# Splitting the attention matmuls of a fused attention and two-MLP kernel from fp32 into float32r high and low parts

## The edit

The score and PV matmuls take float32r operands, each split into a high part, written by ScalarE, and a low part, the rest, which VectorE subtracts; three matmuls (high x high, high x low, low x high) stand in place of each one. The score scale and the 1/8 of the pooling move into the split of k and v. The v weights are padded to 128 columns, with zeros in the other head's half, so that both heads' PV products accumulate into all 128 output partitions: six matmuls, where there were two with 64 columns of weights.

```diff
         q_raw = sb("q_raw", [QT, 2, NJ, 2, D])
-        q_t = sb("q_t", [P, HALF])
+        q_hl = sb("q_hl", [P, 2, HALF], F32R)
         probs = sb("probs", [QT, 2, GRP * SP_])
         stat = sb("stat", [QT, 2, 4, GRP])
-        p_t = sb("p_t", [SP_, 2, HALF])
+        pT_hl = sb("pT_hl", [SP_, 2, 2, HALF], F32R)
         xo_hl = sb("xo_hl", [P, 2, 2, HALF], F32R)
         kv_raw = sb("kv_raw", [SP_, 2, 2, POOL * D])
         k_sum = sb("k_sum", [SP_, 2, D])
-        v_sum = sb("v_sum", [SP_, 2, 2, D])
-
-        k_bd = sb("k_bd", [P, 2 * SP_])
+        v_sum = sb("v_sum", [SP_, 2, D])
+
+        k_bd = sb("k_bd", [P, 2, 2 * SP_], F32R)
+        v_pad = sb("v_pad", [SP_, 2, 2 * P], F32R)
...
+        def v_heads(hl):
+
+            return v_pad[:, hl, :].rearrange("n (x d) -> n x d", d=D)[:, 0:4:3, :]
...
-            nc.gpsimd.memset(k_bd[:], 0.0).then_inc(zeroed, 1)
-            pool.wait_ge(zeroed, 3)
+            nc.gpsimd.memset(k_bd[:].bitcast(F32), 0.0).then_inc(zeroed, 1)
+            nc.gpsimd.memset(v_pad[:].bitcast(F32), 0.0).then_inc(zeroed, 1)
+            pool.wait_ge(zeroed, 4)
...
-                if which == 0 and (hp or not first_batch(b)):
-                    pool.wait_ge(k_turned, b.times(KD, hp))
-                if which == 1 and (hp >= 2 or not first_batch(b)):
-                    pool.wait_ge(pv_ready, b.times(NU, 2 * (hp - 1)))
-                nc.gpsimd.tensor_tensor(k_sum[:] if which == 0 else v_sum[:, hp % 2], raw[:, :, 0:D],
-                                        raw[:, :, D:2 * D], ALU.add).then_inc(kv_pooled, 1)
+                if hp or not first_batch(b):
+
+                    pool.wait_ge((k_turned, v_split)[which], b.times(KD, hp))
...
-                    nc.scalar.copy(q_t[:], q_bank(b, w)[:, 0:HALF]).then_inc(q_copied, 1)
+                    nc.scalar.copy(q_hl[:, 0, :], q_bank(b, w)[:, 0:HALF]).then_inc(q_hi_done, 1)
...
-                        nc.scalar.copy(k_bd[a * D:(a + 1) * D, a * SP_:(a + 1) * SP_],
-                                       k_columns(b, w // 2)[a * D:(a + 1) * D, :]).then_inc(k_copied, 1)
+                        nc.scalar.mul(k_bd[a * D:(a + 1) * D, 0, a * SP_:(a + 1) * SP_],
+                                      k_columns(b, w // 2)[a * D:(a + 1) * D, :],
+                                      SCORE_SCALE).then_inc(k_hi_done, 1)
...
-                    nc.scalar.activation(probs[:, u % 2, :], probs[:, u % 2, :], ACT.Exp,
-                                         scale=SCORE_SCALE).then_inc(exp_done, 1)
+                    nc.scalar.activation(probs[:, u % 2, :], probs[:, u % 2, :], ACT.Exp).then_inc(exp_done, 1)
...
-                    nc.scalar.copy(p_t[:], prob_banks(b)[0:SP_, :, 0:HALF]).then_inc(p_copied, 1)
+                    nc.scalar.copy(pT_hl[:, 0, :, :], prob_banks(b)[0:SP_, :, 0:HALF]).then_inc(p_hi_done, 1)
+                if r == 2 and u % 2 == 1:
+                    act.wait_ge(kv_pooled, kv_count(b, 1, u // 2))
+                    nc.scalar.mul(v_heads(0), v_sum[:], 1.0 / POOL).then_inc(v_hi_done, 1)
...
+                w = q_unit(b, s)
+                if w is not None:
+                    dve.wait_ge(q_hi_done, b.times(NU, w + 1))
+                    if w % 2 == 0:
+                        dve.wait_ge(k_hi_done, b.times(2 * KD, w + 2))
+                    nc.vector.tensor_tensor(q_hl[:, 1, :], q_bank(b, w)[:, 0:HALF], q_hl[:, 0, :].bitcast(F32),
+                                            ALU.subtract).then_inc(q_split, 1)
+                if w is not None and w % 2 == 0:
+                    for a in range(2):
+                        block_at = slice(a * D, (a + 1) * D), slice(a * SP_, (a + 1) * SP_)
+                        low = nc.vector.scalar_tensor_tensor(
+                            out=k_bd[block_at[0], 1, block_at[1]], in0=k_columns(b, w // 2)[block_at[0], :],
+                            scalar=SCORE_SCALE, in1=k_bd[block_at[0], 0, block_at[1]].bitcast(F32),
+                            op0=ALU.mult, op1=ALU.subtract)
+                    low.then_inc(k_split, 1)
...
+                if (r == 2 and 1 <= u < NU) or s == SLOTS - 2:
+                    w = u - 1
+                    dve.wait_ge(p_hi_done, b.times(NU, w + 1))
+                    nc.vector.tensor_tensor(pT_hl[:, 1, :, :], prob_banks(b)[0:SP_, :, 0:HALF],
+                                            pT_hl[:, 0, :, :].bitcast(F32), ALU.subtract).then_inc(p_split, 1)
+                if r == 2 and u % 2 == 1:
+                    dve.wait_ge(v_hi_done, b.times(KD, u // 2 + 1))
+                    nc.vector.scalar_tensor_tensor(
+                        out=v_heads(1), in0=v_sum[:], scalar=1.0 / POOL,
+                        in1=v_heads(0).bitcast(F32), op0=ALU.mult, op1=ALU.subtract).then_inc(v_split, 1)
                 if r == 2 and u < NU:
...
-                    nc.vector.tensor_scalar(stat[:, u % 2, 2, :], stat[:, u % 2, 1, :], EPS, float(POOL),
-                                            ALU.add, ALU.mult).then_inc(eps_done, 1)
+                    nc.vector.tensor_scalar(stat[:, u % 2, 2, :], stat[:, u % 2, 1, :], EPS, None,
+                                            ALU.add).then_inc(eps_done, 1)
...
-                    pe.wait_ge(q_copied, b.times(NU, u + 1))
-                    pe.wait_ge(k_copied, b.times(2 * KD, 2 * (u // 2 + 1)))
+                    pe.wait_ge(q_split, b.times(NU, u + 1))
+                    pe.wait_ge(k_split, b.times(KD, u // 2 + 1))
...
                     for j in range(NJ):
-                        mm = nc.tensor.matmul(score_bank(b, u)[0:QT, j * 2 * SP_:(j + 1) * 2 * SP_],
-                                              q_t[:, j * QT:(j + 1) * QT], k_bd[:], start=True, stop=True)
+                        for n, (left, right) in enumerate(((0, 0), (0, 1), (1, 0))):
+                            mm = nc.tensor.matmul(score_bank(b, u)[0:QT, j * 2 * SP_:(j + 1) * 2 * SP_],
+                                                  q_hl[:, left, j * QT:(j + 1) * QT],
+                                                  k_bd[:, right, :], start=(n == 0), stop=(n == 2))
                     mm.then_inc(scores_ready, 1)
...
-                        pe.wait_ge(p_copied, b.times(NU, max(w - 1, 0)))
+                        pe.wait_ge(p_split, b.times(NU, max(w - 1, 0)))
...
-                    pe.wait_ge(p_copied, b.times(NU, w + 1))
-                    pe.wait_ge(kv_pooled, kv_count(b, 1, w // 2))
+                    pe.wait_ge(p_split, b.times(NU, w + 1))
+                    pe.wait_ge(v_split, b.times(KD, w // 2 + 1))
                     if w >= 2 and not later:
                         pe.wait_ge(x_split, b.times(NU, w - 1))
                     for a in range(2):
-                        mm = nc.tensor.matmul(pv_bank(b, w)[a * D:(a + 1) * D, 0:HALF],
-                                              v_sum[:, (w // 2) % 2, a, :], p_t[:, a, :], start=True, stop=True)
+                        for n, (left, right) in enumerate(((0, 0), (0, 1), (1, 0))):
+                            mm = nc.tensor.matmul(pv_bank(b, w)[:, 0:HALF],
+                                                  v_pad[:, left, a * P:(a + 1) * P],
+                                                  pT_hl[:, right, a, :], start=(a == 0 and n == 0),
+                                                  stop=(a == 1 and n == 2))
                     mm.then_inc(pv_ready, 1)
                 if (r == 2 and 1 <= u < NU) or s == SLOTS - 2:
 
...
```

More of the change, by code:

```diff
@@ L191, in attention_two_mlps @@
         k_turned = sem("k_turned")
-        q_copied = sem("q_copied")
-        k_copied = sem("k_copied")
+        q_hi_done = sem("q_hi_done")
+        q_split = sem("q_split")
+        k_hi_done = sem("k_hi_done")
+        k_split = sem("k_split")
+        v_hi_done = sem("v_hi_done")
+        v_split = sem("v_split")
         scores_ready = sem("scores_ready")
@@ L202, in attention_two_mlps @@
         probs_turned = sem("probs_turned")
-        p_copied = sem("p_copied")
+        p_hi_done = sem("p_hi_done")
+        p_split = sem("p_split")
         pv_ready = sem("pv_ready")
@@ L394, in pool_sum @@
                     pool.wait_ge(kv_add, b.times(4 * KD, 2 * n + i + 1))
-                if which == 0 and (hp or not first_batch(b)):
-                    pool.wait_ge(k_turned, b.times(KD, hp))
-                if which == 1 and (hp >= 2 or not first_batch(b)):
-                    pool.wait_ge(pv_ready, b.times(NU, 2 * (hp - 1)))
-                nc.gpsimd.tensor_tensor(k_sum[:] if which == 0 else v_sum[:, hp % 2], raw[:, :, 0:D],
-                                        raw[:, :, D:2 * D], ALU.add).then_inc(kv_pooled, 1)
+                if hp or not first_batch(b):
+                    pool.wait_ge((k_turned, v_split)[which], b.times(KD, hp))
+                nc.gpsimd.tensor_tensor((k_sum, v_sum)[which][:], raw[:, :, 0:D], raw[:, :, D:2 * D],
+                                        ALU.add).then_inc(kv_pooled, 1)
             def attention_slot(b, s):
@@ L696, in attention_slot @@
```

(2 more changed lines are left out.)

## What the kernel has to compute

```python
k_p = k.reshape(B, H, Sp, pool, D).mean(axis=3)      # Sp = 72, pool = 8
v_p = v.reshape(B, H, Sp, pool, D).mean(axis=3)
scores = scale * np.matmul(q, k_p.transpose(0, 1, 3, 2))
scores = scores - np.max(scores, axis=-1, keepdims=True)
attn = np.exp(scores)
attn = attn / (np.sum(attn, axis=-1, keepdims=True) + 1e-09)
x = np.matmul(attn, v_p)          # then transposed to (B*S, H*D)
h = np.maximum(x @ w_in, 0.0)     # first MLP
x = h * h @ w_out
h = x @ w_in2                     # second MLP
g = np.where(h >= 1, h, np.where(h <= -1, 0.0, (h + 1) ** 2 / 4))
out = g @ w_out2
```

## Where the time went without the edit

| what | value |
|---|---|
| median of 3 runs | 1786.25 us (1784.99 to 1787.97) |
| profiled execution | 1784.99 us, span 1783.2 us |
| mean granted TensorE clock | 0.993 |
| PE busy | 1750.7 us (98%), 8160 instructions |
| DVE / ACT / POOL busy | 761.4 us (43%) / 551.2 us (31%) / 235.8 us (13%) |
| chain that ended last | PE 95%, DVE 2%, DMA 1%, ACT 1%, POOL 1% |
| of it on L657, L684, L700, L672 (attention) | 2%, 2%, 2%, 1% |
| of it on L715, L737 (MLPs) | 44%, 44% |

### One profiled run, no edit

The page is one execution under the profiler, slowest core; times in us unless marked ns, Lnnn a source line. Parts: engine busy times, 40 slices in busy tenths (PEclk is TensorE's granted clock), DMA queues, the critical chain, the costliest instruction groups (busy, mean ns, idle before and its releaser), DMA issues.

```text
span 1783.2 us, 21965 instructions
## 1 busy us (share of the span) xinstructions
PE 1750.7 (98%) x8160; PEld 1412.3 (79%) x8160; DVE 761.4 (43%) x1208; ACT 551.2 (31%) x965; POOL 235.8 (13%) x264
## 2 busy tenths in 40 slices
PE   6899999999999999999999999999999999999999
PEld 4577778777777777778888788888888888888887
DVE  4564444434344443442235434343434343434343
ACT  3444333333333333332224322222222222222222
POOL 5342312313132232320000000000000000000000
PEclk8899999999999999999999999999999999999999
DMA  6454314242242322323025302020101020201000
GB/s 180 133 153 149 91 54 129 74 128 75 70 123 74 122 86 71 119 64 119 1 95 165 119 1 71 1 71 0 71 0 71 0 71 0 71 0 71 0 24 24
DMA packets 122436, 131.03 MB, mean 73 GB/s; under 512 B 44032, under 2 KB 76800, under 8 KB 122368
## 3 DMA queue, kind: packets, MB, share of 16 engines
q1 hardware_dynamic: 122368, 130.05, 23.3%
HBM read 82.84 MB, written 47.19 MB: 73 GB/s over the span
## 4 chain that ended last, share of the span: by engine, by line
PE 95%; DVE 2%; DMA 1%; ACT 1%; POOL 1%; issue 0%; SPq 0%; ACTq 0%; POOLq 0%
PE ps_h L715 44%; PE ps_y L737 44%; PE ps_a L657 2%; PE ps_a L684 2%; PE ps_a L700 2%; PE ps_a L672 1%; DVE sq_f L563 1%; DMA attn_out_hl<-xo_hl 1%; POOL kv_raw L392 0%; DVE probs L543 0%; DVE stat L541 0%; ACT act_f L462 0%; DMA kv_raw<-in_v 0%; DVE w_lo L532 0%; DMA xc<-attn_out_hl 0%
## 5 line engine op out<-in xcount | busy, mean ns | idle before, releaser
L715 PE MATMUL ps_h<-xc,w_hi 128*128 128x512 f32 x2304 | 721.4, 394 | 3.1 <-DMA xc<-attn_out_hl 2.1
L715 PEld LDWEIGHTS ps_h<-xc,w_hi 128*128 128x128 f32 x2304 | 426.5, 188 | 98.5 <-issue 11.7
L715 PE MATMUL ps_h<-xc,w_lo 128*128 128x512 f32 x1152 | 450.3, 391 | 0.0
L737 PE MATMUL ps_y<-w_hi,g_hl 128*128 128x512 f32 x1152 | 378.3, 389 | 3.1 <-DVE stage L587 2.2
L737 PE MATMUL ps_y<-g_hl,w_hi 128*128 128x512 f32 x1152 | 367.3, 400 | 2.6 <-DVE g_hl L567 2.6
L563 DVE TENSOR_TENSOR sq_f<-act_f 128x512 f32<-128x512 f32 x144 | 112.3, 780 | 421.5 <-ACT act_f L462 421.5
L737 PEld LDWEIGHTS ps_y<-g_hl,w_hi 128*128 128x128 f32 x1152 | 210.2, 188 | 58.6 <-issue 15.6
L737 PEld LDWEIGHTS ps_y<-w_hi,g_hl 128*128 128x128 f32 x1152 | 216.3, 188 | 49.0 <-DVE stage L587 2.6
L715 PEld LDWEIGHTS ps_h<-xc,w_lo 128*128 128x128 f32 x1152 | 216.5, 188 | 46.9
L469 ACT ACTIVATE act_f<-act_f,half_bias 128x512 f32<-128x512 f32 x144 | 104.1, 723 | 478.5 <-DVE act_f L574 478.5
L737 PE MATMUL ps_y<-g_hl,w_lo 128*128 128x512 f32 x576 | 226.5, 393 | 0.0
(11 more groups left out here) (52 smaller groups left out, 905.7 us busy)
## 6 DMA issues: line engine op xcount, KB each, us to landing
attn_out_hl<-xo_hl SPq DMA_DIRECT2D x64, 288.0 KB, 2.3
xc<-attn_out_hl SPq DMA_DIRECT2D x36, 512.0 KB, 3.9
mlp_out_hl<-stage SPq DMA_DIRECT2D x36, 512.0 KB, 4.3
xc<-mlp_out_hl SPq DMA_DIRECT2D x36, 512.0 KB, 5.9
kv_raw<-in_k SPq DMA_DIRECT2D x32, 288.0 KB
q_raw<-in_q SPq DMA_DIRECT2D x128, 72.0 KB, 2.0
kv_raw<-in_v SPq DMA_DIRECT2D x32, 288.0 KB
out<-stage SPq DMA_DIRECT2D x36, 256.0 KB, 2.1
```

Of the source, the lines that this page charges most:

```text
L715: mm = nc.tensor.matmul(ps_h[:, f % 2, :], left[:, f, kd * P:(kd + 1) * P], xc[:, buf, right, kd, :], start=(kd == 0 and n == 0), stop=(kd ...
L737: mm = nc.tensor.matmul(ps_y[:, m, :], left, right, start=(f == 0 and n == 0), stop=(f == NF - 1 and n == 2))
```

## Forecast, written ahead of the run

The prediction took TensorE to set the time almost everywhere: 1786 us before, plus 34 us for longer scores and PV in 56 units and some 8 us for the first batch, gave 1828 us, range 1798 to 1908.

## Timing with the edit

New time over old: 1.0088, so slower.

The changed kernel takes 1800.87 us (median; 1799.42 to 1802.85), the kernel before 1785.62 us beside it: ratio 1.0088, 95% interval 1.0074 to 1.0102, or 15 us slower. The forecast was 42 us slower.

The account below looks back on a forecast made before the run.

Parts of the forecast that it names:

- Together +0.6 us for 56 units is 34 us.: TensorE beside the first MLP: scores and PV each hold it 0.3 us longer a unit, 34 us over 56 units.
- The estimate of 0.15 us for a PV pass: TensorE's PV product: six float32r passes spaced 0.15 us, 0.9 us a unit, 0.3 us more than before.
- The score passes were put at 0.11 us: TensorE's scores: nine float32r passes spaced 0.11 us, 1.0 us a unit, 0.3 us more than before.
- The weight-load record of 188 ns: Each TensorE pass needs its own weight load, recorded at 188 ns for 128 float32r columns.
- What VectorE and ScalarE gain in work fits in; it adds waits in the first batch alone.: Low halves of q, k, probabilities, v: perhaps 1.5 us a unit, fitting in as VectorE is busy 43.27 of 100 us.
- The first batch, "some 8 us": First batch's eight units, partly at 1.2 GHz and with the longer chain: some 8 us added.
- Short float32r passes at the fp32 rate of 0.24 us each: Slower rival on TensorE: nine score passes take 2.16 us, +92 us over 64 units, about 1905 us; no separate chance.
- The way to a faster kernel: Weight loads hide fully; scores fall 0.15 us a unit, PV rises 0.1: 1782 us; chance of faster 0.06.

## Looking back

### Why the prediction was wrong

The direction was right, the size and the reason were not: 42 us were forecast, 15 us came (ratio 1.0088, interval 1.0074 to 1.0102). That the direction came out is luck in the main: the term that was to bring 34 of the 42 us is zero, and the wait that brought most of the 15 was ruled out.

**Main cause.** Beside the first MLP, three times a chunk, VectorE's subtraction for the low part of g, which that MLP's second product takes, runs while GpSimd adds up k or v for the pooling, and takes 1.65 us instead of 0.69. Before the change the adds lay almost 2 us earlier; the new low parts of the probabilities and of v, which VectorE computes ahead of the row sum that GpSimd waits for, pushed them there. With the new low parts of q (0.45 us) and k (0.46 us) behind it, VectorE frees the PSUM bank of the scores too late, and TensorE, which was busy 99.41 of 100 us there before the change and is busy 98.05 now, waits, for 0.74 us in the place looked at. So it is in 18 places, three in each of the last six chunks that have attention beside them, and such a chunk takes 1.84 us longer for it. In the first such chunk the subtraction takes 1.28 us, beside GpSimd's scaling of the probabilities, and TensorE waits three times for 0.23 us. Holding GpSimd's adds back until that chain was through, with all else as in the changed kernel, brought 1800.87 down to 1787.96 us (ratio to before 1.0011). Leaving out the added subtractions brought it to 1784.49 us. Both are needed for the 18 waits: without the added subtractions, or without the adds beside them, they are gone. The slow subtraction by itself is not enough: before the change it took 1.67 us in three places of the first chunk too, and no score matmul waited.

**"Together +0.6 us for 56 units is 34 us."** The prediction held that the nine score passes and six PV passes of a unit hold TensorE 0.6 us longer than the five fp32 matmuls. This term failed; it is zero. With all fifteen float32r passes a unit and no added subtractions the kernel ran at 0.9992 of the time before (0.9982 to 1.0001), and with the old fp32 matmuls and all subtractions it still took 1800.76 us. The estimate of 0.15 us for a PV pass was good (0.87 / 6 = 0.145 us), but fp32 PV was priced at its own 0.64 us and a lag of 0.1 us that was to stay. What was missed is that fp32 PV also stretched the three q transposes ahead of it, 0.34 us where they now take 0.20, and that its lag of 0.11 us goes with it; counted so, PV with transposes costs 1.07 us against 1.09. The score passes were put at 0.11 us and took 0.74 / 9 = 0.082 us. The weight-load record of 188 ns is a duration, not a spacing, and was no bound: the loads of the new PV passes are recorded at 188 ns too, with the passes 0.145 us apart.

**"What VectorE and ScalarE gain in work fits in; it adds waits in the first batch alone."** This is the step that hid the cause, and it failed too. It was argued from VectorE's busy share (43% of a chunk stage; it rose to 54%). The share says nothing of one slot in which VectorE, in program order, stands between two TensorE steps 3.5 us apart. The amount was estimated well (1.5 us a unit; VectorE's subtractions alone take about 1.6: 0.45 for q, 0.75 for the probabilities, and half of 0.46 and 0.28 for k and v, which serve two units), and it did fit, as the kernel with GpSimd's adds held back shows. Its arrival did not: the row sum queued behind the new low parts, so GpSimd's work slid by almost 2 us relative to TensorE's and ran into VectorE's. The Trainium skill, "SBUF — State Buffer", section "Who interferes with whom", says that a VectorE instruction with two SBUF inputs contends with a GpSimd instruction that reads SBUF, and that one with at most one, outside the modes in which VectorE uses both of its port pairs, does not. The trace agrees: the subtraction slowed to 1.65 us has both inputs in SBUF, while those of q and k, with one input in PSUM, took their usual time beside the second add: 0.45 us for the one of q, 0.46 us for the two of k. The page's exclusive hold of the shared ports fits too: the subtraction ended at 422.49 us, 0.54 us after GpSimd's first add ended at 421.95, as if it had run only from about then on. In the kernel before, VectorE's square of 0.97 us, with both inputs in SBUF as well, ended 0.55 us after the pair of adds (433.98 and 433.43 us). That the ports are the reason is the page's account; the runs show the overlap and the durations.

**The first batch, "some 8 us".** This was the price of the batch whose attention runs by itself at the start, with TensorE partly at 1.2 GHz and VectorE's chain longer. The first MLP matmul, behind the first batch, starts 2.9 us later (50.88 to 53.76 us), the second chunk 5.1 us later; without the added subtractions the first MLP matmul starts at 50.97 us and the second chunk 1.0 us later. So about 4 us belong to the longer VectorE chain: 2.8 in the first batch, the rest in the first chunk. Holding GpSimd's adds back does not bring these back: with it the second chunk starts 6.0 us later than before the change.

**The rivals.** Short float32r passes at the fp32 rate of 0.24 us each, priced at 1905 us (1786, 92, 17 for PV and 8 for the first batch make 1903), did not occur (0.082 us a pass). The way to a faster kernel, scores shorter by 0.15 us a unit, did not either: they cost 0.79 us against 0.74 with their lag. The Trainium skill, "TensorE: Matmul & The Clock Gate", section "Back-to-back issue gap", gives about 81 ns a matmul in a stream of load and matmul pairs at 128 columns and about 131 ns at 512. The 82 ns at 144 columns agree; the 226 ns of this kernel's float32r passes of 512 columns do not, so the agreement of the one is no proof of the rule.

Left open: which part of those 4 us belongs to q, k, the probabilities or v; whether the three waits of the first chunk go when GpSimd's scaling is moved, which was not tried; and whether PV with unpadded weights would be faster in float32r, which was not tried.

### What to carry to other kernels

When TensorE is 98% busy, work added to another engine still costs time if that engine stands between two TensorE steps in program order: follow its chain slot by slot, with the arrival of what it waits for, and with what GpSimd reads at the same moment. Where a VectorE instruction takes over twice its usual time, look for a GpSimd span across it; holding the GpSimd work back brought back 12.9 of the 15 us here with no work removed. Then look at the trace again: putting the row sum first, so that the adds came earlier, only moved the wait to another PSUM bank and cost 10 us more. To price a matmul form, count from the first start of the group ahead to the start after the group behind, as a form changes what its neighbours cost.

### What the hardware showed that was not expected

- GpSimd and VectorE slow each other: the pair of pooling adds took 2.08 us by itself and 2.91 us beside VectorE's square and the low part of g, which itself went from 0.69 to 1.65 us. In the kernel before, the same pair, begun 1.66 us ahead of the square, still took 2.08 us, and only the square was slowed, from 0.69 to 0.97 us.
- Nine float32r passes of 144 columns (0.74 us) with 0.05 us of lag behind them take about as long as three fp32 matmuls of the same shape (0.64 us and 0.1 us of lag).
- The granted clock in the records does not show the slow start. In the changed kernel the six PV passes at 18.93 us took 1.59 us up to the next group, against 0.87 us later, while the granted clock of the window from 10 to 20 us reads 1.00, the 2.4 GHz level. Every window of 10 us up to 60 us reads 1.00, though the PV passes at 52.15 us still take 1.61 us. In the kernel before, the windows from 30 to 60 us read 0.67, 0.50 and 0.81. So the granted clocks of the two kernels in the first batch can't be compared. In the timeline, and as windows (us, busy PE, PEld, DVE, ACT, POOL, clock, DMA, GB/s):

```profile
18.93 1.79 PE L725 MATMUL ps_y<-pT_hl,v_pad 72*128 72x288 f32 x6
20.52 1.16 PE L743 MATMUL ps_y<-ident,probs 96*72 96x96 f32 x6
```

```profile
10.00:20.00 10.00, 8.07 (x46) 7.22 (x46) 7.16 (x18) 3.61 (x9) 3.97 (x5) 1.00 0.35 99
```
